# Identity transposes in three of TensorE's waits, in a fused attention and experts kernel

## What was changed

After the four opening groups PE transposes the identity 40 times into the bank `O`. After the rank matmuls it does so 28 times into `Y`, and after the matmuls of the token table 36 times into `Y`. Nothing reads these results, and nothing waits for them; the first real writes of both banks start anew.

```diff
                     group(g, T[g % TR]).then_inc(t_filled, 1)
+                for n in range(40):
+                    nc.tensor.transpose(O[:, 0:P], ident[:, :], ident[:, :])
                 for b in range(3):
                     scores(0, 0, 0, b, True)
                 over_pairs(pe, body)
...
                 last.then_inc(ranks_ready, 1)
 
+                def busy(count):
+
+                    for n in range(count):
+                        nc.tensor.transpose(Y[:, 0:P], ident[:, :], ident[:, :])
+
+                busy(28)
 
                 for t in range(NT):
...
                 last.then_inc(inverse_out, 1)
+                busy(36)
```

## The computation

```python
def reference(q, k, v, ...):
    q_pool = q.reshape(B, H, S // 2, 2, D).mean(axis=3)      # (4, 8, 576, 64)
    scores = q_pool @ k.transpose(0, 1, 3, 2) / sqrt(D)      # rows of 1152
    x = (softmax(scores) @ v)                                # to (2304, 512)
    e_idx = argmax(x @ w_gate)                               # 8 experts, one for each token
    for e in range(8):
        y[e_idx == e] = gate * eom * (relu(x @ w1[e]) @ w2[e])   # w1 (512, 1024), w2 (1024, 512)
    g = y @ w2_gate                                          # (512, 1536)
    return (g * sigmoid(g) * (y @ w2_val)) @ w2_out
```

## Baseline

| what | value |
|---|---|
| median of 3 runs | 1444.78 us (1444.0 to 1448.49) |
| the profiled execution's own time | 1446.43 us |
| its span | 1444.7 us |
| PE busy | 1358.1 us (94%) |
| DVE / ACT / POOL busy | 866.3 / 621.3 / 382.7 us |
| mean granted clock of TensorE | 0.976 |

### Profiler output for the unedited kernel

How to read it: one execution, slowest core, us unless ns; L and a number is a source line. 1 busy time by engine, 2 the same in 40 slices (tenths; PEclk the granted TensorE clock), 3 DMA queues, 4 the chain that set the end, 5 groups by cost and what they waited for, 6 DMA issues and landing times. The chain is left out here.

```text
span 1444.7 us, 24541 instructions
## 1 busy us (share of the span) xinstructions
PE 1358.1 (94%) x7653; PEld 1197.4 (83%) x7653; DVE 866.3 (60%) x1622; ACT 621.3 (43%) x1523; POOL 382.7 (26%) x307
## 2 busy tenths in 40 slices
PE   4999999999999999559979999989999999999998
PEld 3788888888888888447867888868999999999997
DVE  2899999999999998774434444436532323332232
ACT  3888888888888887311143011005411111111111
POOL 4122222222222235586498022023001010200000
PEclk9999999999999999769989999999999999999999
DMA  7755555556656664266366221016300000000000
GB/s 167 172 128 127 126 126 126 130 130 133 132 131 133 134 133 124 98 210 217 119 221 223 66 82 65 15 45 181 110 30 15 30 15 31 15 22 1 0 23 22
DMA packets 125343, 144.91 MB, mean 100 GB/s; under 512 B 48416, under 2 KB 91040, under 8 KB 123360
## 3 DMA queue, kind: packets, MB, share of 16 engines
q1 hardware_dynamic: 110192, 103.37, 29.2%
q10 hardware_dynamic: 11648, 29.36, 6.3%
q0 software_dynamic: 3440, 11.27, 2.7%
HBM read 84.48 MB, written 19.66 MB: 72 GB/s over the span
## 5 line engine op out<-in xcount | busy, mean ns | idle before, releaser
L637 ACT ACTIVATE p_hl<-ps_t 128x512 fp32r<-128x512 f32 (+1 forms) x336 | 196.0, 586 | 79.7 <-PE ps_t L812 77.5
L761 DVE TENSOR_TENSOR p_hl<-ps_t,p_hl 128x512 fp32r<-128x512 f32 (+1 forms) x336 | 217.4, 667 | 14.3 <-ACT p_hl L637 8.4
L893 PE MATMUL ps_o<-p_hl,v_hl 128*128 128x512 f32 x558 | 198.4, 436 | 0.0
L812 PE MATMUL ps_t<-ident,probs 128*128 128x128 f32 x1296 | 196.2, 273 | 0.8 <-DVE p_hl L761 0.4
L812 PEld LDWEIGHTS ps_t<-ident,probs 128*128 128x128 f32 x1296 | 160.0, 140 | 27.0 <-DVE p_hl L761 3.5
L653 ACT ACTIVATE probs<-ps_s_late,neg_max 128x384 f32<-128x384 f32 x288 | 165.2, 578 | 28.3 <-DVE neg_max L704 26.3
L1714 ACT ACTIVATE silu<-ps_g 128x384 f32<-128x384 f32 x72 | 35.4, 492 | 315.8 <-PE ps_g L1820 315.7
L927 PE MATMUL ps_s_late<-kq_t 128*128 128x384 f32 x640 | 159.8, 360 | 9.1 <-ACT probs L653 7.7
L1767 DVE TENSOR_TENSOR silu<-ps_g,silu 128x384 f32<-128x384 f32 x72 | 40.1, 558 | 212.0 <-ACT silu L1714 212.0
L1139 POOL TENSOR_TENSOR w_parts<-raw_w,w_parts 128x1024 fp32r<-128x1024 f32 x56 | 132.0, 2395 | 99.7 <-ACT w_parts L1207 99.7
L1207 ACT ACTIVATE w_parts<-raw_w 128x1024 fp32r<-128x1024 f32 x56 | 58.5, 1058 | 220.4 <-POOL w_parts L1139 97.7
(11 more groups left out here) (202 smaller groups left out, 2862.2 us busy)
## 6 DMA issues: line engine op xcount, KB each, us to landing
raw_w<-in_moe_w ACTq DMA_DIRECT2D x56, 512.0 KB, 4.1
kq_t<-kept_rows SPq DMA_DIRECT2D x30, 608.0 KB, 6.3
kq_t<-kept_rows SPq DMA_DIRECT2D x32, 320.0 KB, 7.1
raw_k<-in_k SPq DMA_DIRECT2D x32, 288.0 KB, 5.6
raw_v<-in_v SPq DMA_DIRECT2D x16, 576.0 KB, 4.8
kq_t<-kept_rows SPq DMA_DIRECT2D x30, 288.0 KB, 6.6
raw_q<-in_q SPq DMA_DIRECT2D x32, 256.0 KB, 4.1
y_by_slot<-x_out SPq DMA_DIRECT2D x25, 256.0 KB
```

Of the source, the lines that this page charges most:

```text
L637: nc.scalar.activation(p_hi[prob_ring(kind, m)][:, 0:w], T[ring(kind, j)][:, 0:w], ACT.Copy).then_inc(hi_ready, 1)
L761: nc.vector.tensor_tensor(p_lo[n][:, 0:w], t[:, 0:w], p_hi[n][:, 0:w].bitcast(F32), ALU.subtract).then_inc(t_free, 1)
L812: last = nc.tensor.transpose(dst[:, n * P:(n + 1) * P], src, ident[:, :])
L893: last = nc.tensor.matmul(sums_of(kind, what)[:, :], v_hl[v_par][:, c * P:(c + 1) * P], part[:, :], start=(i == 0 and n == 0), stop=(i == ...
```

## Expected

The prediction saw PE on the opening's round of scores, maximum and exponential, and nearly always busy from 44 us. It took 1444.8 us less 2.7 (opening) and 0.25 (routing), giving 1441.8 us, range 1439.6 to 1444.8.

## Timing with the edit

The kernel needs nearly the same time, 0.19% less.

Over 20 runs of each, the changed kernel took 1443.64 us (median), the kernel before 1445.14 us. The ratio of the runs is 0.9981, with a 95% interval of 0.9972 to 0.9990: 2.7 us less, from 1.4 to 4.0. The medians are only 1.5 us apart because the two sets differ in shape: 8 of the 20 runs of the kernel before took 1448.4 to 1450.7 us, none of the changed kernel took over 1445.13 us. The profiled execution of the changed kernel took 1443.39 us, its span is 1441.6 us and its mean granted clock 0.979.

The account below looks back on a forecast made before the run.

Parts of the forecast that it names:

- from 44 us on PE is nearly always busy, so this stays: After the opening: PE is nearly always busy from 44 us on, so the opening's 2.7 us saving stays.
- The clock rises within the 40 transposes: Opening: the clock rises after four to five us of work, the remaining transposes take half, ending near 18 us.
- The ring then runs fast from the start, 2.7 us: Opening's scores, maximum, exponential: fast from the start, saving 2.7 us together over the first five tiles.
- The size of the ring's gain: Opening: about 0.6 us for each of the first three tiles, 0.7 for the fourth, 0.15 for the fifth.
- 0.25 us ahead of the gathers: Routing: 28 transposes fill a 6.4 us wait and speed the token matmuls, saving 0.25 us ahead of gathers and POOL.
- The 2.4 us of the first expert are lost: First expert: 36 transposes speed its matmuls by some 2.4 us, lost because DVE's hidden rows follow an instruction lasting until POOL's splits end.
- The way to slower: Opening and routing: clock does not rise, the 40 end 1.2 us late, the 36 some 2.7; 1448.7 us; slower had chance 0.05.

## Looking back

### Why the prediction was right in its number and wrong in its reasons

The forecast was 1441.8 us, or 3.0 us less, against a measured ratio of 0.9981, 2.7 us less (the medians differ by 1.5 us, the changed kernel's is 1443.64 us). That agreement is luck: it rests on a place that the forecast never mentions.

**The main cause.** The kernel before issues two stores of zeros late, and DVE waits for them near 68 us (1.42 us idle in its profile, 0.59 us in that of the changed kernel). PE then idles, and in the profile before its granted clock fell to 0.55 in the 3 us behind it, where six matmuls took 1.52 us instead of 0.87 us. Measured against the old kernel with the stores issued earlier, that cost 2.30 us in the profiled execution before, and 4.67 us in that of the kernel with routing's transposes alone.

With the stores issued some 6 us earlier and no other change, the old kernel took 1443.77 us, ratio 0.9976 (0.9964 to 0.9988), and had no long run in 12; the changed kernel's median is 1443.64 us, so keeping clear of this place is all but the whole of what the change gives. With the opening's transposes alone the kernel took 1443.65 us, with routing's alone 1448.90 us, so it is the opening's that do it. With both the move and the change it took 1443.12 us: beyond keeping clear of this place, the change is worth about 0.65 us by the medians, and there the intervals overlap.

The stretch was read as "from 44 us on PE is nearly always busy, so this stays", and that step hid the place: a busy share of 99% (544.2 of the 550 us from 44 to 594 us) says nothing of one wait of 1 us and the slow clock behind it.

**"The clock rises within the 40 transposes": right.** The 40 transposes of the opening took 5.45 us where the slow pitch would give 8.9 us, and ended at 17.3 us (forecast 18), clear of the scores.

**"The ring then runs fast from the start, 2.7 us": wrong; this is the step that failed.** The ring is the opening's round of scores, maximum and exponential, one for each tile, and the forecast had the first five tiles shortened. Two scores took 0.62 us instead of 1.01 us, then the granted clock fell to its lower level within 1.5 us of the first score (its mean is 0.76 between 19 and 22 us and 0.50 between 22 and 25 us). PE had ended the transposes early, because the clock rose among them, and had idled for 2.4 us. In the two traces with about that much idle (2.40 and 2.29 us) the clock fell within a us of the first score, in the three with less (0.82, 1.38 and 1.55 us) it did not; that the idle time is the reason is likely, but no run varied it alone. It also rose later than before: four scores at 33.8 us took 1.65 us, before 1.18 us. From first scores to first product it saved 0.03 us. With the opening's transposes alone PE idled for only 0.82 us behind them; the clock held until past 25 us and fell in the midst of the ring, and 0.8 us was saved. The Trainium skill, in TensorE: Matmul & The Clock Gate, Part 1, calls the number of slow matmuls at a kernel's start "run-variable". The two traces agree: by the slow pitch of 0.22 us and the fast one of 0.115 us (36 transposes in 4.13 us), some 8 of the same 40 transposes ran slow in the changed kernel and some 17 with the opening's alone (estimates, from 5.45 and 6.48 us in all).

**The size of the ring's gain was too high as well.** With 12 more transposes for each of four tiles the clock stayed at its higher level, a tile took 3.13 us instead of 3.60 us (0.47 us, forecast 0.6), and then PE waited 1.15 us for POOL, whose sums hang on the next pair's loads. All told 1.2 us, and not even that was seen at the end (1444.51 us).

**"0.25 us ahead of the gathers": near.** The 28 transposes were to speed the matmuls of the token table by this much. From the first matmul of the rank count to the first gather it is 10.94 us with them and 11.08 us in the kernel before, 0.14 us less. With the routing's transposes alone the kernel took 1.0005 (0.9993 to 1.0016) of the time before: no gain that can be measured.

**"The 2.4 us of the first expert are lost": right.** The first expert's matmuls, behind the 36 transposes, ended 2.7 us earlier against POOL's splits, and the wait behind them grew by 2.67 us, to 15.51 us, as DVE's one long instruction (17.68 us) still ended with POOL's splits, 0.2 us behind them.

**The way to slower**, a clock that does not rise, so that the transposes outlast their waits, did not come: PE idled behind the 40 for 2.40 us, behind the 28 for 1.70 us and behind the 36 for 1.17 us.

**What stays open** is how the opening's transposes keep the kernel clear of the zeros. They move the start of the pairs by 0.2 to 1.2 us, and SyncE's issues moved too: from its first copy near 40 us to the zeros it is 22.5 and 22.4 us in the changed kernel and with the opening's transposes alone, 23.0 us before and 23.3 us with routing's alone. The difference is mostly one load of Q, which SyncE took 1.18 us to issue in the first two traces and 2.08 and 2.20 us in the others; why is not known. But with 12 more transposes for each of four tiles it is also 23.3 us, the load took 2.23 us, the wait is 1.35 us, and there the clock did not fall, nor did any of 12 runs exceed 1445.8 us. So two things are at work, a shorter wait and a clock that survives it, and no run here separates them. Two of the 12 runs with the opening's transposes alone were still long (1446.66 and 1449.38 us).

### What to carry to other kernels

Look at every run's time, not at the median alone: 8 of 20 runs of the old kernel 4 to 5 us above the others said that something in it sometimes goes wrong, and such a place is worth mending itself. Here that is done by issuing two stores of zeros ahead of eight small loads, which gives 3.5 us (ratio 0.9976) without one extra instruction; the loads are then issued until 71.2 us and first used at 75.1 us, so they are still in time. Work that only warms TensorE's clock pays only for as long as the real work behind it keeps the clock up: here it fell again 0.9 us into that work, with 2.4 us of idle time between the two, and where only 0.82 us lay between them some 7 us into it. And when a forecast agrees with the measured time, still ask where in the trace the time was won: here 1.9 of the 2.1 us gained in attention lay 50 us behind the opening's transposes.

### What the runs showed of the hardware

- The granted clock of TensorE fell in the midst of work, not in the idle time: in the changed kernel 0.9 us after the first score (near 20.6 us), behind an idle time of 2.4 us, and with the opening's transposes alone between 25 and 28 us, where no idle time of PE was over 1.43 us.
- The same wait met either fate. In the kernel before DVE waited 1.42 us and PE idled for 0.98 us ahead of its next matmuls, and the granted clock fell (0.55 from 72 to 75 us). With the opening's ring filled by further transposes DVE waited 1.35 us, PE idled for the same 0.98 us and was as busy around it (5.00 of the 6 us from 66 to 72 us, against 4.93 us before), and the clock held at 1.00.
- What the clock takes behind a short wait can exceed the wait: with routing's transposes alone DVE's next instruction came 1.93 us late, and another 2.74 us were lost behind it, with the granted clock at 0.50 from 72 to 78 us.
